# Attention kernel: the order of V moves, memory-row spreads and exponential, and two added products a pair on TensorE

## What was changed

It has three parts. In `spread_memv` GpSimd's wait for ScalarE's copies stands behind the first spread instead of ahead of it. In ScalarE's step `move_v` stands ahead of `exp`. And TensorE gets `keep_clock` between `turn_a` and `attend`: two products of the identity (128 x 128) with `mkB` (256 columns each), whose results nothing reads; they go into the PSUM bank `psT[0]`, once the queries of pair g+2 have been copied out of it. It is left out for the last two pairs.

```diff
@@ spread_memv (GpSimd)
                 pool.wait_ge(v_moved_dve, g + 1)
-                pool.wait_ge(v_moved_act, g + 1)
                 pool.wait_ge(memv_loaded[i], (b * (PPB // 2) + m // 2 + 1) * 32)
                 pool.wait_ge(k_ordered, after)
                 pool.sem_inc(pool_passed, 1)
                 nc.gpsimd.tensor_copy(vB[i][0:NM, 0:CH, 0:D],
                                       mvn[i][0:NM, :].unsqueeze(1).to_broadcast([NM, CH, D])
                                       ).then_inc(memv_half, 1)
+                pool.wait_ge(v_moved_act, g + 1)
                 pool.wait_ge(memv_half, g + 1)
@@ TensorE
+            def keep_clock(b, m):
+                g = b * PPB + m
+                pe.wait_ge(q_copied, g * 2 + 1)
+                for half in range(2):
+                    mm(psT[0][:, half * 2 * P:(half + 1) * 2 * P], ident[:, :], mkB.rearrange("p h n -> p (h n)"),
+                       start=True, stop=True)
@@ step (TensorE)
                 turn_a(b, m)
+                if not (last and m >= PPB - 2):
+                    keep_clock(*after(2))
                 attend(b, m)
@@ step (ScalarE)
                 if not (last and m == PPB - 1):
+                    move_v(*((b, m + 1) if m + 1 < PPB else (b + 1, 0)))
                     exp(*((b, m + 1) if m + 1 < PPB else (b + 1, 0)))
-                if not (last and m == PPB - 1):
-                    move_v(*((b, m + 1) if m + 1 < PPB else (b + 1, 0)))
```

## The program it belongs to

```python
# q, k, v: (4, 8, 768, 64); mem_k, mem_v: (4, 8, 8, 64)
for c in range(24):                      # chunks of 32 rows
    k_ctx = k[:, :, c*32-16 : c*32+40]   # 16 rows to the left, 8 to the right, cut at the ends
    k_full = concat(mem_k, k_ctx)        # 8 memory rows and up to 56 others
    v_full = concat(mem_v, v_ctx)
    scores = (q_c @ k_full.T) / 8
    a = exp(scores - max(scores));  a = a / (sum(a) + 1e-9)
    out[:, :, chunk c] = a @ v_full
x = moe_soft(rows of out);  result = moe_top2(x)
```

## Where the time went without the edit

| what | value |
|---|---|
| median of three runs | 669.5 us |
| the profiled execution's own time | 671.03 us |
| its span | 669.3 us |
| TensorE busy | 556.6 us, 83% |
| VectorE / ScalarE / GpSimd busy | 54% / 38% / 38% |
| granted TensorE clock, mean over the span | 0.915 of full speed |

### One profiled run, no edit

The page is one execution under the profiler, slowest core; times in us unless marked ns, Lnnn a source line. Parts: engine busy times, 40 slices in busy tenths (PEclk is TensorE's granted clock), DMA queues, the critical chain, the costliest instruction groups (busy, mean ns, idle before and its releaser), DMA issues.

```text
span 669.3 us, 15342 instructions
## 1 busy us (share of the span) xinstructions
PE 556.6 (83%) x5286; PEld 340.3 (51%) x5287; DVE 360.3 (54%) x594; ACT 256.9 (38%) x552; POOL 252.8 (38%) x201
## 2 busy tenths in 40 slices
PE   4867888786968986690699999989799999999992
PEld 3756777675624553290244554545345545444440
DVE  4465556577673225968656666646466646422220
ACT  2665667575311002002144444434244434434440
POOL 2554445545000000404053544636354556544221
PEclk9899869697989997786699999999899999999996
DMA  6589889875989999957534544462735333433332
GB/s 175 151 198 240 223 197 217 217 186 151 332 302 356 396 399 408 409 210 201 169 40 104 115 107 103 78 148 34 173 53 159 50 50 50 57 46 48 47 47 32
DMA packets 97329, 111.75 MB, mean 167 GB/s; under 512 B 34407, under 2 KB 63991, under 8 KB 97287
## 3 DMA queue, kind: packets, MB, share of 16 engines
q1 hardware_dynamic: 85798, 88.83, 43.4%
q0 software_dynamic: 11488, 22.37, 20.1%
HBM read 87.72 MB, written 21.36 MB: 163 GB/s over the span
## 4 chain that ended last, share of the span: by engine, by line
PE 48%; DMA 26%; DVE 7%; issue 5%; ACT 4%; POOL 4%; SPq 3%; POOLq 0%; ACTq 0%; DVEq 0%
PE ps L915 27%; DMA out_dram<-comb,arena 9%; DMA out_dram<-logits,arena 9%; DMA arena<-in_v_dram 4%; DMA arena<-in_moe_w_dram 3%; PE ps L906 3%; PE ps L684 2%; PE ps L642 2%; PE ps L882 2%; POOL arena L526 2%; POOL arena L531 2%; PE ps L654 2%; PE ps L658 2%; PE ps L723 2%; SPq L472 1%
## 5 line engine op out<-in xcount | busy, mean ns | idle before, releaser
L915 PE MATMUL ps<-arena 128*128 x1320 | 301.7, 382 | 5.8 <-issue 5.0
L915 PEld LDWEIGHTS ps<-arena 128*128 128x128 f16 x1320 | 126.0, 98 | 146.3 <-issue 14.6
L1506 DVE SCALAR_TENSOR_TENSOR arena<-ps,arena 128x1024 f16<-128x1024 f32 x55 | 67.4, 1225 | 153.2 <-ACT arena L1094 153.2
L1094 ACT ACTIVATE arena<-ps 128x512 f16<-128x512 f32 x110 | 59.7, 594 | 133.1 <-PE ps L906 133.1
L603 POOL DMA_INDIRECT out_dram<-logits,arena x28 | 51.0, 1820 | 95.2 <-ACT logits L1106 51.7
L603 POOL DMA_INDIRECT out_dram<-comb,arena x27 | 50.9, 1884 | 85.6 <-DMA out_dram<-logits,arena 68.5
L594 POOL DMA_INDIRECT arena<-c_rows,arena x55 | 60.8, 1105 | 33.2 <-DVE arena L1418 16.7
L684 PE MATMUL ps<-arena 128*32 128x128 f32 x768 | 30.9, 321 | 21.7 <-POOL arena L531 16.0
L526 POOL COPY arena<-small 8x1536 f32<-8x1536 f32 x16 | 23.4, 1460 | 59.0 <-ACT arena L1011 56.1
L1103 ACT ACTIVATE small<-arena,stat 128x1 f32<-128x1 f32 x55 | 16.2, 295 | 66.7 <-PE ps L915 33.4
L906 PEld LDWEIGHTS ps<-small,arena 128*128 x440 | 30.7, 98 | 19.9 <-issue 7.1
(11 more groups left out here) (243 smaller groups left out, 716.0 us busy)
## 6 DMA issues: line engine op xcount, KB each, us to landing
arena<-in_moe_w_dram SPq DMA_DIRECT2D x26, 2048.0 KB, 16.5
arena<-in_moe_w_dram SPq DMA_DIRECT2D x24, 512.0 KB, 5.4
out_dram<-zeros POOLq DMA_DIRECT2D x2, 3200.0 KB, 17.5
arena<-in_v_dram SPq DMA_DIRECT2D x30, 208.0 KB
arena<-in_q_dram SPq DMA_DIRECT2D x16, 384.0 KB, 4.2
arena<-in_k_dram SPq DMA_DIRECT2D x16, 384.0 KB, 4.5
arena<-arena SPq DMA_DIRECT2D x16, 128.0 KB, 2.4
arena<-c_rows,arena POOLq DMA_INDIRECT x55, 3.3
```

The source lines that it names most:

```text
L915: last = mm(psY[par], hT[par][:, ph, c, :], W2[:, bass.ds(expert, 1), pw, c, :].rearrange("p o n -> p (o n)"), start=(c == 0 and ph == 0 a ...
L1094: nc.scalar.activation(hT[par][:, 0, 4 * n:4 * n + 4, :].rearrange("p c n -> p (c n)"), psH[par][:, n, :], ACT.Relu).then_inc(relu_act, 1)
L1506: V.scalar_tensor_tensor(out=hT[i % 2][:, 1].rearrange("p c n -> p (c n)"), in0=psH[i % 2].rearrange("p a n -> p (a n)"), scalar=0.0, in1= ...
```

## Forecast, written ahead of the run

Bound in the attention: a loop of landing, moves, spreads, reorder and next load, 18.8 us a lap. Gains of 1.3, 2.2, 1.1, 2.85 and 0.3 less 0.15 x 3 make 7.3 us: 662.2 us, range 657 to 668.5.

## Timing with the edit

The kernel now needs 1.2% less time.

The changed kernel takes 660.7 us (median of four executions, 659.4 to 663.3), the kernel before in the same comparison 670.7. The ratio is 0.988, with a 95% interval from 0.984 to 0.992: 8.1 us faster at a base of 670, where 7.3 were forecast. The profiled execution took 663.25 us, its span is 661.5.

The account below looks back on a forecast made before the run.

Parts of the forecast that it names:

- The shape behind a landing: Even pairs, values landing at T: first spread T+1.45, second ends T+4.54, `attend` T+4.65; 0.55 us each, 2.2 for four.
- The start: Spread 0's first half falls into the wait for ScalarE, ending 1.6 us earlier; 1.3 us counted for the first lap.
- The laps: Five laps between even landings, pair 2 to pair 12: about 91 us instead of 94.1.
- The term of 2.85 us for pair 12: Pair 12: `attend` at T+4.65 instead of T+7.5, with the clock kept and the moved wait; gain 2.85 us.
- kept at 2.4 GHz: TensorE's clock, held up by the products, lets pair 12 reach `attend` at T+4.65 with the moved wait.
- The sum: Whole kernel: 1.3 + 2.2 + 1.1 + 2.85 + 0.3 = 7.75, less 0.15 x 3, so 7.3 us faster.
- about 160: Sign: `attend` of pair 15 ends at about 160 us; otherwise the forecast is wrong.
- The products: TensorE before `attend`: 0.86 us at 2.4 GHz, 1.7 at 1.2; cost 0 to 0.15 fast, about 0.9 in slow odd pairs.
- slower: Rival: products at 1.2 GHz make TensorE the bound, up to 0.9 us in even pairs too; +5, 674.5 us; chance 0.10.
- Clock falls anyway: Rival: TensorE's four low-clock stretches stay, nothing extra for pair 12; gain 3.7 to 4.2 us, 665.5; chance 0.22.
- Absorbed: Rival: loads start earlier but land no earlier; only start and last pairs gain, 2.3 us, 667.2; chance 0.13.
- More than forecast: Rival: clock kept, odd spreads earlier, last two pairs at 2.4 GHz; 4 us more, 658; chance 0.10.

Follow-up runs that it names:

- e1: Kernel before with only GpSimd's wait for ScalarE's moves put behind the first spread; no reordered moves, no products: ratio 0.986 to before.
- e10: Kernel before with only ScalarE's moves put ahead of the exponential, the old spread wait kept: ratio 1.004 to before.
- e12: Changed kernel without the products (moved spread wait and order of moves), the same kernel as e2 run in set 3: ratio 0.992 to before.
- e3: Kernel before with only the two products a pair added: ratio 1.001 to before.
- e2: Changed kernel without the products, so moved spread wait and order of moves alone: ratio 0.987 to before.
- e8: Changed kernel without products in the loop, but with unread products around the last two pairs and ahead of the next stage: ratio 0.985 to before.
- set 2: A later measurement set with its own runs of the kernel before; the unaltered changed kernel ran in it again: ratio 0.988 to before.
- e11: Changed kernel with odd pairs issuing the next stage's weight pieces ahead of SyncE's wait for the reorder: ratio 0.982 to before.
- e9: e8 with odd pairs issuing the next stage's weight pieces ahead of SyncE's wait for the reorder: 657.2 us, ratio 0.977 to before.
- e4: Changed kernel with queries and keys reordered ahead of the spreads in even pairs: median 675.7 us against 673.6 before, no ratio.
- e7: Changed kernel with three more products in even pairs, ahead of the keys' transposes: ratio 0.988 to before.

## Review

### Why the prediction was right, point by point

**The shape behind a landing: right.** T+1.47, T+4.54 and T+4.64 against 1.45, 4.54 and 4.65 in pair 12, and pair 10 the same. In pairs 4 and 8 the spreads are right and `attend` is 0.25 us later, in pairs 2 and 6 it is 1.1 later. e1 shows that this wait carries the gain.

**The start: right, as far as one set can show it.** Between e10 and e12, in one set, the moved wait brings the landing of pair 2 forward by the 1.3 us of the forecast; between e3 and e1 it is 1.2. In the two main traces it came 2.45 us earlier. I took the keys' load as the limit of the first lap; it is issued 1.3 us earlier (28.68 for 30.00), as I had it, but the queries ahead of it 2.2 us earlier (27.05 for 29.24), and they are transferred in the meantime.

**The laps: the number came, the cause of it isn't shown.** 89.6 us for five against the "about 91" of the text. One lap gained 0.6, one lost 0.5, and three gained 1.1 to 1.75 us each. But with the old wait five laps took from 88.2 (e10) to 94.2 us, and with the new one 85.4 and 89.0 in two traces of one kernel, so 4.6 us between two traces is within the scatter. Which share comes from the odd pairs, whose spreads also came earlier, wasn't measured.

**The term of 2.85 us for pair 12: right in place, wrong in cause.** The pair did reach T+4.65, and I gave that to the clock kept by the products. e2 reaches T+4.64 without products. e3, with them, stays at T+7.57 and gains nothing (1.001). Even e10, without products and with the old wait, has `attend` at T+5.24 there. What makes an even pair late by over 2 us is a long low stretch just ahead of it, and where that falls differs from trace to trace: ahead of pair 12 before and in e3, ahead of pair 10 in e12 (from about 98 to 112 us; `attend` of pair 10 at T+7.01). So 2.2 of the 2.85 us are the luck of the trace that was read. The step "kept at 2.4 GHz" is the one that failed, as a cause: the products' term should have been about nothing.

**The sum: right by luck in its parts.** By the ratios the moved wait alone brings 9 us, where its terms in my sum (1.3, 2.2 and part of the rest) come to 4 or 5, and the products bring nothing where I had 2.85 less 0.45 for them: one term too small, one too large. In the two main traces `attend` of pair 12 starts 9.8 us earlier (134.48 for 144.28): 2.45 from the start, 4.6 from the laps, 2.75 from the pair itself. The attention ends at 157.3, not at the "about 160" that the prediction named as a sign, and PEclk is 0.94, not above 0.95. The 2 us that the next stage gave back in this trace weren't in my sum either; they depend on the clock at which that stage's first transposes run, which differs between traces for no reason that was tested (see e8).

**The products: sized right.** The four instructions start 0.22 us apart, as forecast, and take 1.03 us from the start of the first to the end of the last (0.86 forecast); at the lower clock it is 1.87 to 1.92. In fast odd pairs `attend` starts 1.70 us behind the start of `turn_a`, with the products (51.58 to 53.28) as without (54.74 to 56.44 before): no cost. At the lower clock they cost 0.8 to 1.0 us in even pairs (pair 2: T+5.71 for T+4.95). The main text had a wait of 2 us that "hides either" there, which was wrong; the rival "slower" had it right. No ratio shows the cost.

**The rivals.** "Clock falls anyway" is right about the clock: it fell in two stretches inside the loop in the first trace and in four in the second (set 2), of 3 to 3.5 us each, and at the end. Only the long stretches of the kernel before (up to 13.5 us) are missing, as they are in e10 (7 us at most). The sentence of the Trainium skill ("TensorE: Matmul & The Clock Gate", "HAM oscillation — how this bites in real kernels") fits: the waits for transfers stayed, and so did low stretches. But the price I gave to it, losing the 2.85, was wrong, since e1 and e2 have the full gain without the products. "Absorbed" was wrong as put, the landings did move; whether it is right as a limit, as for e11, stays open. "More than forecast" didn't come: the last `attend` still ran at the lower clock (2.79 us). "Slower" didn't come either; and its sum had a slip, since with one new slow pair its own terms give 3.4 + 4.5 - 4.6, 3.3 us slower, and not even.

**What stays open.** Why the moved wait brings 9 us, when the counted effects give 3 to 5. Whether the moves ahead of the exponential and the products in the loop are worth anything within some 0.5% either way. And how much of e8's lead is real.

### What to carry to other kernels

A wait on two producers ahead of work that needs only one is worth splitting when that work stands in the queue on which the next load depends; here one moved line was the whole gain (e1). Before paying for a faster clock or a shorter chain, ask what sets the pace of the loop: where it is the landing of transfers, look for the holes in them and put independent transfers there, ahead of the blocking wait in the issuing queue (e9, e11). And work moved ahead in a queue brings its own waits along (e4), so list them first. And before sizing a term from one trace, ask whether it is there in every execution: a late pair after a low stretch was read as something to be won back, and it moved about from trace to trace.

### What the runs showed of the hardware

- Four f32 matmul instructions of 256 columns over the whole array took 1.03 us together at 2.4 GHz and 1.87 to 1.92 at 1.2.
- The clock fell in waits of an even pair even with the products in them (pairs 2 and 6 of the changed kernel, pair 10 of e3). From 30 to 140 us the granted clock was 1.00 in e11; e9, with laps as short and no products there, had two low stretches of 3.5 us, and e7, with more products and longer laps, one of 7 us.
- Where such a stretch lies isn't fixed: the changed kernel had two inside the loop in one trace and four in another.
- The spread's two copies took 1.45 to 1.48 us each in every run, beside whatever VectorE and ScalarE did.
